# An attention block on one TensorE: heads in pairs on the two row halves of the array

**Trace summary.** The page is one execution under the profiler, slowest core; times in us unless marked ns, Lnnn a source line. Parts: engine busy times, 40 slices in busy tenths (PEclk is TensorE's granted clock), DMA queues, the critical chain, the costliest instruction groups (busy, mean ns, idle before and its releaser), DMA issues.

```text
span 1086.1 us, 18925 instructions
## 1 busy us (share of the span) xinstructions
PE 1045.2 (96%) x6936; PEld 925.6 (85%) x6936; DVE 551.9 (51%) x1314; ACT 504.3 (46%) x1081; POOL 307.6 (28%) x536
## 2 busy tenths in 40 slices
PE   6789999999999999999999999999999999999998
PEld 3467777777777699999999999989998989989897
DVE  8867777767777523222312232775444444444543
ACT  7887676666766533121212122554344343443433
POOL 5037776767767463000000033650000000000000
PEclk9989999999999999999999999999999999999999
DMA  5871332422431132000000012310000000000000
GB/s 132 244 214 37 95 94 56 133 52 58 132 76 42 51 116 79 1 0 0 0 0 0 0 46 72 98 59 30 1 1 29 0 29 0 0 29 0 30 1 30
DMA packets 93157, 56.00 MB, mean 52 GB/s; under 512 B 61345, under 2 KB 78753, under 8 KB 93089
## 3 DMA queue, kind: packets, MB, share of 16 engines
q1 hardware_dynamic: 92992, 55.11, 17.8%
q10 hardware_dynamic: 96, 0.00, 0.0%
HBM read 39.46 MB, written 15.63 MB: 51 GB/s over the span
## 4 chain that ended last, share of the span: by engine, by line
PE 86%; DVE 9%; issue 2%; ACT 1%; DMA 1%; POOL 0%; SPq 0%; ACTq 0%
PE ps L1012 39%; PE ps L1072 18%; PE ps L1040 7%; PE ps L918 7%; PE ps L938 5%; PE ps L950 5%; DVE xT L802 3%; DVE s_sb L751 3%; PE ps L903 2%; DVE k_lo L769 2%; PE ps L998 2%; DVE pt_t L760 1%; PE ps L977 1%; DMA bias_h<-bias_scratch 0%; DVE p_t L740 0%
## 5 line engine op out<-in xcount | busy, mean ns | idle before, releaser
L1012 PE MATMUL ps<-x_hi,w_all 128*128 128x384 f32 x1632 | 437.1, 335 | 0.3 <-issue 0.3
L1012 PEld LDWEIGHTS ps<-x_hi,w_all 128*128 128x128 f32 x1632 | 296.9, 188 | 5.3 <-issue 1.0
L1012 PE MATMUL ps<-x_lo,w_all 128*128 128x384 f32 x816 | 273.2, 335 | 0.0
L1072 PE MATMUL ps<-w_all,g_hi 128*128 128x512 f32 x576 | 179.7, 393 | 0.0
L751 DVE CUSTOM_DVE_ANT_0 s_sb<-ps,bias_h 128x576 f32<-128x576 f32 (+1 forms) x160 | 120.2, 752 | 78.4 <-PE ps L938 60.8
L504 POOL TENSOR_TENSOR w_all<-raw,w_all 128x256 fp32r<-128x256 f32 x104 | 80.4, 806 | 274.4 <-ACT w_all L627 270.1
L1012 PEld LDWEIGHTS ps<-x_lo,w_all 128*128 128x128 f32 x816 | 153.2, 188 | 3.9
L583 ACT ACTIVATE probs<-s_sb,row_min 128x576 f32<-128x576 f32 (+1 forms) x160 | 124.6, 779 | 34.4 <-DVE row_min L751 32.9
L471 POOL TENSOR_SCALAR probs<-probs,row_inv 128x512 f32<-128x512 f32 (+1 forms) x160 | 108.2, 690 | 106.2 <-DVE row_inv L731 106.2
L1072 PEld LDWEIGHTS ps<-w_all,g_hi 128*128 128x128 f32 x576 | 106.3, 188 | 19.2 <-issue 1.2
L1072 PE MATMUL ps<-w_all,g_lo 128*128 128x512 f32 x288 | 113.9, 395 | 0.0
(11 more groups left out here) (87 smaller groups left out, 1391.0 us busy)
## 6 DMA issues: line engine op xcount, KB each, us to landing
bias_scratch<-p_t SPq DMA_DIRECT2D x36, 296.0 KB, 3.7
bias_h<-bias_scratch SPq DMA_DIRECT2D x32, 288.0 KB, 4.2
raw<-in_moe_w_out SPq DMA_DIRECT2D x22, 256.0 KB, 3.0
raw<-in_moe_w SPq DMA_DIRECT2D x18, 256.0 KB, 3.2
out<-o_sb SPq DMA_DIRECT2D x18, 256.0 KB, 2.1
q_in<-in_q SPq DMA_DIRECT2D x32, 128.0 KB, 2.4
k_in<-in_k SPq DMA_DIRECT2D x32, 128.0 KB, 2.4
v_in<-in_v SPq DMA_DIRECT2D x32, 128.0 KB, 2.3
```

Of the source, the lines that this page charges most:

```text
L1012: last = pe.matmul(ps[:, bank, 0:BLK], w[:, at:at + P], x[:, kt, :], start=(kt == 0 and n == 0), stop=(kt == KT - 1 and n == 2))
L1072: last = pe.matmul(ps[:, O_BANK + t, :], g[:, ft % 4, t * P:(t + 1) * P], w[:, wout_d(ft):wout_d(ft) + DM], start=(opens and i == 0), stop ...
```

**Starting point.**

| quantity | value |
|---|---|
| median of 3 runs | 1086.34 us (1085.83 to 1088.53) |
| profiled execution: its own time / its span | 1088.05 us / 1086.1 us |
| TensorE busy (PE) over the span | 1045.2 us, 96% |
| VectorE / ScalarE / GpSimd busy over the span | 51% / 46% / 28% |
| share of the chain that ended last on TensorE | 86% |
| stretch 120 to 180 us (attention), busy of 60 us: PE, DVE, ACT, POOL | 56.32, 43.24, 41.12, 41.86 |
| stretch 400 to 460 us (dense stages), the same | 60.00, 16.66, 14.40, 15.63 |
| granted TensorE clock in both stretches, share of full | 1.00 |

**Reference program.**

```python
scores = scale * np.matmul(q, k.transpose(0, 1, 3, 2))      # 576 x 576 for each of 32 heads
scores = scores + bias.transpose(2, 0, 1)[None, :, :, :]    # bias: a small network of log(1+|i-j|) / log(1+i)
scores = scores - np.max(scores, axis=-1, keepdims=True)
attn = np.exp(scores)
attn = attn / (np.sum(attn, axis=-1, keepdims=True) + 1e-09)
x = np.matmul(attn, v)                                      # then transposed to 2304 tokens x 512
...
h = np.maximum(np.maximum(x @ w1, x @ w2), x @ w3)          # 512 -> 768
x = h @ w_out                                               # 768 -> 512
...
h = x @ w_in                                                # 512 -> 2048
g = np.where(h >= 1, h, np.where(h <= -1, 0.0, (h + 1) ** 2 / 4))
out = g @ w_out                                             # 2048 -> 512
```

**Patch.** Two heads are now worked on together. A slot is one tile of query rows of both heads (80 slots for the 16 pairs of heads).

- Scores: head 0 stands in array rows 0 to 63, head 1 in rows 64 to 127. A slot has three products of split parts for each of two column halves and two heads: 12 matmuls of 64 rows and 288 columns, with the heads alternating, into four PSUM banks (one set of banks; before, two sets of two).
- Probabilities are turned in blocks of 64 x 128 with the two row halves alternating, into two banks: 16 transposes per slot where there were 4 per tile of one head. ScalarE copies one bank, VectorE the other.
- q and k of both heads are turned as they come from memory, one block of 128 x 128 each per slot, along with the last 64 columns of both heads' probabilities, into a third bank. ScalarE copies that bank to SBUF, and GpSimd splits q and k from there. Before, GpSimd made duplicates first, and ScalarE and VectorE split from PSUM.
- The product with the values is cut into pieces, one in each slot. GpSimd normalises 576 columns in one instruction.

```diff
     MAIN = T * P
     HC = S // 2
     PAIRS = B * H
+    GROUPS = PAIRS // 2
+    NU = GROUPS * NT
+    LAG = 3
+    RING = LAG + 2
     KT = DM // P
...
-            k_hi = sb("k_hi", [P, 2, S], F32R, c=att)
-            k_lo = sb("k_lo", [P, 2, S], F32R, c=att)
+            qk_hi = sb("qk_hi", [P, 2, 2, NT * P], F32R, c=att)
+            qk_lo = sb("qk_lo", [P, 2, 2, NT * P], F32R, c=att)
             bias_h = sb("bias_h", [P, 2, NT, S], c=att)
-            s_sb = sb("s_sb", [P, 2, S], c=att)
-            probs = sb("probs", [P, 2, NT, S], c=att)
-            p_tail = sb("p_tail", [P, NT, 2, HALF], c=att)
+            s_sb = sb("s_sb", [P, 4, S], c=att)
+            probs = sb("probs", [P, RING, 2 * S], c=att)
             p_t = sb("p_t", [P, 2, 2, T, S], c=att)
             bias_o = p_t[:, :, :, :, :].rearrange("p i e c j -> p (i e c j)")[:, 0:4 * BW].rearrange("p (e y) -> p e y", e=4)
-            pt_t = sb("pt_t", [P, 2, S], c=att)
-            row_min = sb("row_min", [P, 2, NT], c=att)
-            row_sum = sb("row_sum", [P, 2, NT], c=att)
-            row_den = sb("row_den", [P, 2, NT], c=att)
-            row_inv = sb("row_inv", [P, 2, NT], c=att)
+            tqk = sb("tqk", [P, 2, 3, NT * P], c=att)
+            row_min = sb("row_min", [P, RING, 2], c=att)
+            row_sum = sb("row_sum", [P, RING, 2], c=att)
...
+        def tile_of(w):
+
+            u = w - LAG
+            return u if 0 <= u < NU else None
+
+        def turns_of(w):
+
+            at = (0, 2, 4, 5)[w] if w < 4 else w + 2
+            return [j for j in range(NT + at, NT + at + (2 if w < 2 else 1)) if j < NU]
+
+        def stage_at(w):
+
+            u = w - LAG
+            return u // NT % 2, u % NT * P
+
+        def row_halves(t):
+
+            return 2 if t < T else 1
+
+        def staged(w, n):
+
+            par, at = stage_at(w)
+            if n and w < 2:
+                par, at = 1 - par, stage_at(w + NT)[1]
+            return par, slice(at, at + P)
+
+        def y_count(u):
+
+            return T * (u // NT) + min(u % NT, T)
...
+            def load_k(i):
+
+                par = i % 2
+                x = k[i % B, 2 * (i // B), :, :]
+                sp.dma_start(k_in[:, par, 0:T, 0, :],
+                             x[0:MAIN, :].rearrange("(t p) d -> p t d", t=T)).then_inc(qk_in[par], 16)
+                sp.dma_start(k_in[0:HALF, par, T, 0, :], x[MAIN:S, :]).then_inc(qk_in[par], 16)
+                x = k[i % B, 2 * (i // B) + 1, :, :]
+                halves = x[0:MAIN, :].rearrange("(t r p) d -> r p t d", t=T, r=2)
+                sp.dma_start(k_in[HALF:P, par, 0:T, 1, :], halves[0]).then_inc(qk_in[par], 16)
+                sp.dma_start(k_in[0:HALF, par, 1:NT, 1, :], halves[1]).then_inc(qk_in[par], 16)
+                sp.dma_start(k_in[0:HALF, par, 0, 1, :], x[MAIN:S, :]).then_inc(qk_in[par], 16)
+
...
+            def high_turned(w):
+
+                for n, j in enumerate(turns_of(w)):
+                    i, t = j // NT, j % NT
+                    par, at = staged(w, n)
+                    pool.wait_ge(t_cp, w + 1)
+                    if i >= 2:
+                        pool.wait_ge(s_ps, 2 * NT * (i - 1))
+                    pool.tensor_scalar(qk_hi[:, i % 2, :, t * P:t * P + rows[t]], tqk[:, par, 1:3, at.start:at.start + rows[t]],
+                                       1.0, 1.0, ALU.mult, ALU.mult).then_inc(hi_ok, 1)
+
+            def low_turned(w):
+
+                for n, j in enumerate(turns_of(w)):
+                    i, t = j // NT, j % NT
+                    par, at = staged(w, n)
+                    pool.wait_ge(hi_ok, j + 1)
+                    pool.tensor_tensor(qk_lo[:, i % 2, :, t * P:t * P + rows[t]], tqk[:, par, 1:3, at.start:at.start + rows[t]],
+                                       qk_hi[:, i % 2, :, t * P:t * P + rows[t]].bitcast(F32),
+                                       ALU.subtract).then_inc(lo_ok, 1)
+
+            def denominators(u):
+
+                r = u % RING
+                pool.wait_ge(p_exp, 2 * u + 2)
+                pool.tensor_scalar(row_den[:, r, :], row_sum[:, r, :], 1e-9, 1.0, ALU.add,
+                                   ALU.mult).then_inc(den_ok, 1)
+
+            def normalise(u):
+
+                n, r = rows[u % NT], u % RING
+                pool.wait_ge(inv_ok, u + 1)
+                for h in range(2):
+                    pr = probs[0:n, r, h * S:(h + 1) * S]
+                    pool.tensor_scalar(pr, pr, row_inv[0:n, r, h:h + 1], 1.0, ALU.mult, ALU.mult).then_inc(p_norm, 1)
+
+            def slot(w):
+
+                high_turned(w)
+                if w < 2:
+                    low_turned(w)
+                if w:
+                    normalise(w - 1)
+                if w < NU:
+                    denominators(w)
+                if w >= 2:
+                    low_turned(w)
...
+            def exponent(u, h):
+                n, r = rows[u % NT], u % RING
+                act.wait_ge(s_bias, 2 * u + h + 1)
+                if u >= RING and h == 0:
+                    act.wait_ge(px_ps, u - RING + 1)
+                    act.wait_ge(py_ps, y_count(u - RING + 1))
+                    act.wait_ge(t_ps, u - RING + LAG + 1)
+                act.activation(probs[0:n, r, h * S:(h + 1) * S], s_sb[0:n, (2 * u + h) % 4, :], ACT.Exp, scale=-1.0,
+                               bias=row_min[0:n, r, h:h + 1], accum_out=row_sum[0:n, r, h:h + 1]).then_inc(p_exp, 1)
+
+            def copy_upper(u):
+
+                i, t = u // NT, u % NT
+                act.wait_ge(px_ps, u + 1)
+                if u == 0:
+                    for e in range(4):
+                        act.wait_ge(bias_free[e], 16 * (NSUP // 4 + 1))
+                if t == 0 and i >= 2:
+                    act.wait_ge(o_ps, 2 * (i - 2) + 2)
+                act.activation(p_t[:, i % 2, :, :, t * P:t * P + HALF].rearrange("p h c j -> p (h c) j"),
+                               ps[:, X_BANK, :].rearrange("p (c j) -> p c j", j=HALF), ACT.Copy).then_inc(p_cx, 1)
...
+            def copy_turned(w):
+
+                js, u = turns_of(w), tile_of(w)
+                act.wait_ge(t_ps, w + 1)
+                if u is not None and u % NT == 0 and u // NT >= 2:
+                    act.wait_ge(o_ps, 2 * (u // NT - 2) + 2)
+                if w >= 2 * NT:
+                    act.wait_ge(lo_ok, min(w - 2, NU))
+                if w < 2:
+                    for n in range(2):
+                        par, at = staged(w, n)
+                        last = act.activation(tqk[:, par, 1:3, at],
+                                              ps[:, T_BANK, 2 * n * P:2 * (n + 1) * P].rearrange("p (a j) -> p a j", a=2),
+                                              ACT.Copy)
+                else:
+                    par, at = staged(w, 0)
+                    a, b = (0 if u is not None else 1), (3 if js else 1)
+                    last = act.activation(tqk[:, par, a:b, at],
+                                          ps[:, T_BANK, a * P:b * P].rearrange("p (a j) -> p a j", j=P), ACT.Copy)
+                last.then_inc(t_cp, 1)
...
+            def add_bias(u, h):
+                i, t = u // NT, u % NT
+                n = rows[t]
+                if i % B == 0:
+                    dve.wait_ge(bias_in[h][t], 16 * (1 + h) * (i // B + 1))
+                dve.wait_ge(s_ps, 2 * u + 2)
+                if 2 * u + h >= 4:
+                    dve.wait_ge(p_exp, 2 * u + h - 3)
+                dve.tensor_tensor_reduce(s_sb[0:n, (2 * u + h) % 4, :].rearrange("p (c x) -> p c x", c=2),
+                                         ps[0:n, 2 * h:2 * h + 2, 0:HC],
+                                         bias_h[0:n, h, t, :].rearrange("p (c x) -> p c x", c=2), -SCALE, 3.0e38,
+                                         ALU.add, ALU.min, row_min[0:n, u % RING, h:h + 1]).then_inc(s_bias, 1)
...
+            def copy_lower(u):
+
+                i, t = u // NT, u % NT
+                dve.wait_ge(py_ps, y_count(u) + 1)
+                if u == 0:
+                    for e in range(4):
+                        dve.wait_ge(bias_free[e], 16 * (NSUP // 4 + 1))
+                if t == 0 and i >= 2:
+                    dve.wait_ge(o_ps, 2 * (i - 2) + 2)
+                dve.tensor_copy(p_t[:, i % 2, :, :, t * P + HALF:(t + 1) * P].rearrange("p h c j -> p (h c) j"),
+                                ps[:, Y_BANK_P, :].rearrange("p (c j) -> p c j", j=HALF)).then_inc(p_cy, 1)
...
+            def slot(w):
+                i, t = w // NT, w % NT
+                if t == 3 and i >= 1:
+                    output(i - 1, 0)
+                if t == 0 and i >= 2:
+                    output(i - 2, 1)
+                if w < NU:
+                    add_bias(w, 0)
+                    add_bias(w, 1)
+                    if w:
+                        inverse(w - 1)
+                if w == NU:
+                    inverse(NU - 1)
+                if tile_of(w) is not None and tile_of(w) % NT < T:
```

(137 more changed lines are left out.)

386 lines of the change are left out of this document (110 added, 276 removed).

**Effect.** New time over old: 0.961, so faster.

The changed kernel takes 1044.79 us (median of 4 runs, 1042.22 to 1045.96) beside 1086.57 us for the kernel before; the ratio is 0.961, with a 95% interval of 0.9587 to 0.9633. That is 41.8 us less. In the profiled executions the spans are 1086.1 and 1042.0 us, 44.1 us apart. All of it arises before the dense stages' second product, whose first matmul starts at 391.54 us before and at 347.42 us after, also 44.1 us apart; behind it both kernels do the same work. The first dense matmul starts 41.3 us earlier (373.05 and 331.79), and the other 2.9 us lie in the stretch where the values of the last heads still stand between the matmuls of the first dense product.

What follows compares the result with a forecast made beforehand. Attention was taken as bound by TensorE, busy 94%; 14.6 us of work plus 2 for layout changes made 16.6 to 17.3 with waits, instead of 19.7; sixteen pairs saving about 2.2 each, 35 us, gave 1051 us, range 1020 to 1098.

Steps and rivals of the forecast that it cites:

- The main cause: In attention's scores, row halves of the array work at once: six pairs of score matmuls a slot at about 0.13 us each.
- inferred from the values: Column halves work at once in the values, 0.12 us an instruction against 0.15 between score matmuls; the same expected of row halves.
- The strongest way to the slower side: Row halves don't overlap in scores and transposes: two heads take about 22.5 us, 45 us more in all, 1132 us.
- changes of layout: Four changes of array layout per slot, estimated at 0.1 us, add 2 us for two heads.
- scores: Score matmuls of two heads: 0.8 us a slot, 4.0 us for five slots instead of 6.1, before changes of layout.
- probabilities turned: Transposes of two heads' probabilities: eight pairs cost 0.8 us, five slots 4.1, against about 4.3 before.
- q, k and the last columns turned: Whole blocks of q, k and tails, three a slot: 1.7 us for two heads instead of 2.1, before changes of layout.
- values: Product with the values for two heads: stays at 4.8 us, before changes of layout.
- waits: Some waits on TensorE, included in the 16.6 to 17.3 us for two heads.
- turning gains nothing: Transposes of probabilities: four of 64 columns took 0.39 us, nearly what 128 columns take, so half blocks in pairs save nothing.
- the 2.2 that the forecast carried on: Saving in attention for each of sixteen pairs of heads, about 2.2 us, 35 us in all.
- transposes and values should cover the wait for two bias additions: With one set of score banks, the next scores wait for two bias additions of 0.75 us, which other TensorE work should cover.

**Why the prediction was right.**

It forecast 1051 us (1020 to 1098) and faster; 1044.79 us was measured, 41.8 us less than before instead of 35.

The main cause is the one named: two heads' score matmuls, each on 64 rows of the array, run at once. A pair of them starts every 0.13 us, as one matmul of 128 rows did. When the two heads' score matmuls were set apart, with other work between them, the kernel took 1124.7 us, 80 us more, and was slower than the kernel before at 1087 us; some 55 of the 80 us are the lost overlap, the rest waits for bias additions (15) and a longer stretch at 1.2 GHz (10). With the heads merely one after the other it took 1072.9 us, since the last three matmuls of one head still ran beside the first three of the next. The Trainium skill says the same in "TensorEngine Tiling (Array Packing)", Key Properties: different tiles of the array can load weights and multiply in parallel. The trace agrees for two row halves, and adds that it happens only among near neighbours in the queue.

That row halves would overlap was inferred from the values, which use the two column halves: 0.12 us for a matmul of 256 columns, under the 0.15 of a score matmul of 288. Per column these are 0.47 and 0.52 ns, nearly the same, so the inference was thin, and luck had a part in it. The records of single instructions bear it out better: the values' matmuls of the two heads start 0.007 us apart, and the next two 0.21 us later.

The strongest way to the slower side, halves that don't overlap, was priced at 1132 us. It did not happen, and its price was too low. It leaves out the changes of layout that the forecast itself counts, 2 us for a pair of heads, and the kernel whose scores alone don't overlap, with the probabilities still turned on both halves at once, already took 1124.7 us; turning them one half after the other cost 20 us by itself.

The terms for a pair of heads, forecast against measured, with 0.5 us of the forecast's changes of layout put to each of the four kinds of work in five slots (a slot is one tile of query rows of both heads):

| us for a pair of heads | forecast | measured |
|---|---|---|
| scores | 4.5 | 4.85 |
| probabilities turned | 4.6 | 3.15 |
| q, k and the last columns turned | 2.2 | 2.10 |
| values | 5.3 | 5.67 |
| waits | up to 0.7 | 0.34 |
| sum | 16.6 to 17.3 | 16.11 |

A change of layout was estimated at 0.1 us; measured 0.09 to 0.11. The Trainium skill has a rule for it in "TensorEngine Tiling (Array Packing)", Key Properties: a switch of tiling mode drains the engine. The trace agrees, with 0.22 us from the last half-row scores to a whole block instead of 0.13. With one switch in a slot spared the kernel took 1038.1 us, 6.7 less, of which about 5 came in the slots.

The term that was mis-sized is the turning of the probabilities. I had taken 0.10 us for a pair of 64-column transposes, as four single ones took 0.39 us before, and concluded that turning gains nothing. But the 0.39 us hold the change of layout behind the four, which the forecast counts once more by itself: eight single ones in the changed kernel's short slot take 0.59 us. Sixteen half blocks in pairs took 0.64 us, against 0.87 for the eight whole blocks of before. With whole blocks put back the kernel took 1057.8 us, so half blocks are worth 13 us. With the row halves one after the other it took 1064.6 us.

The closeness of the total is in part luck, as several errors offset each other. From 19.7 us before to 16.6 to 17.3 after are 2.4 to 3.1 us for a pair, not the 2.2 that the forecast carried on, so its own terms give 1037 to 1048 us. The saving was 3.3 us for a pair (19.4 to 16.1). Scores gave 2.0 of it, turning 0.9, and 0.7 came from waits of TensorE for VectorE's splits that are gone; the values took 0.5 back. In 16 pairs that would have been 53 us instead of 35, and the spans differ by 44.1, because the start of attention, which was not foreseen, took 9 back.

There, in the fourth slot, TensorE waits 5.67 us for the third pair's q and k, which are issued late on the one queue of loads. The granted clock had gone to 1.2 GHz at 66.8 us, before this wait, and stays there until 83.9 us. With these loads moved ahead, into a time when the queue only waited, the clock was 0.97 from 75 to 90 us instead of 0.70, and the kernel took 1038.0 us, 6.8 less. The same loads placed in the stage before gave 1042.3 us: attention began 5 us later, behind bias stores that were issued later. About 2 us of the difference between 53 and 44 were not assigned.

Of the single set of score banks I wrote that transposes and values should cover the wait for two bias additions. They did in four slots of five; in the slot with the short tile TensorE idled 0.41 us. With one piece of the values moved into that slot the kernel took 1038.6 us, 6.2 less. Late loads and uneven pieces mended together gave 1032.6 us, 0.9492 of the kernel before; adding the spared layout change gave 1031.9 us, no measurable difference, since TensorE then idled again.

**What to carry to other kernels.**

Where a contraction has only 64 rows, two independent products on the two row halves, alternating in the queue and writing to different PSUM banks as here, take the time of one. Check in the timeline that they really start in pairs, for the same matmuls in another order lost 28 us here, and 80 us when they stood apart. Before a block is priced from its distance to the next one, take out the change of layout at its end, or it is counted twice. When slots become shorter, look at the first few slots for loads that are now wanted sooner than the queue issues them, and at the shortest slot for a buffer chain that it no longer covers. A load that is moved earlier should go where its queue waits anyway, not where other transfers depend on it.

**What the runs showed of the hardware that I had not expected.**

- Overlap of row halves reaches over a few instructions: of two runs of six matmuls on different halves, three ran side by side, and of two runs of eight transposes also three. Transposes on one half ran beside score matmuls on the other.
- Matmuls on different row halves don't start in the order of the queue. With the two heads' scores set apart, transposes of the probabilities start at 205.63 and 205.76 us, ahead of score matmuls at 205.88 and 206.02 us that stand before them.
- Eight 64 x 64 transposes on one row half alone take 0.59 us in the changed kernel's short slot (203.69 to 204.28), and sixteen in pairs on both halves take 0.64. With the halves in turn sixteen took 0.94 us. Single ones start 0.06 us apart, and so do pairs.
- From 66.8 to 83.9 us, behind standstills of about 1 us and through one of 5.67 us, the changed kernel ran at 1.2 GHz: score pairs started every 0.24 us at 81 us, and every 0.13 us again from 84 us. With the two heads' scores apart TensorE was busy for 15.0 of 15 us between 90 and 105 us and still had 1.2 GHz, until 113.2 us.
